# Fills, turns of the identity, the last tile, the first k's queue and the exponential of an attention and expert kernel

### Which function is being tuned?

```python
# q, k, v: (4, 12, 448, 64); x: 1792 tokens of 768; everything f32
q_n, k_n = rmsnorm(q, g_q), rmsnorm(k, g_k)
scores = q_n @ k_n.T / sqrt(64)
attn = exp(scores - scores.max(-1)); attn /= attn.sum(-1) + 1e-9
x = (attn @ v), heads side by side                  # (1792, 768)
x = relu(x @ w_in)**2 @ w_out                       # d_ff 2048
e = argmax(x @ w_gate)                              # one of 8 experts for each token
out = p[e] * sigmoid(x @ w_output_gate)[e] * (relu(x @ w1[e]) @ w2[e])   # 768 x 1024, 1024 x 768
```

### What does the change do?

The exponential of a head becomes one instruction over all four banks of scores, which waits for both halves of the scores and counts for two. The first head's k is loaded from ScalarE's queue. Of the six fills of operands with constants, four move from GpSimd to VectorE. TensorE turns the identity 112 times, not 96, into another bank, and 14 times more behind the first rows. In the last tile ScalarE scales one half of the output and VectorE the other.

```diff
--- before.py
+++ after.py
@@ -438,7 +438,8 @@
                 own, _ = half(r)
                 sp.dma_start(v_ones[r][:, :, own], v_rows[ds(i, 1)].rearrange("a p t d -> (a p) t d")).then_inc(v_loaded[r], 16)
 
-            load_qk(0, 0)
+
+            sp.dma_start(qk_raw[0][:, 0], q_rows[0]).then_inc(qk_loaded[0], 16)
             load_qk(0, 1)
             with nc.allow_non_contiguous_dma("gains, once"):
                 for c, g in enumerate((g_q, g_k)):
@@ -521,9 +522,8 @@
                 pool.memset(v_ones[r][:, :, half(r)[1]], 1.0).then_inc(ones_set, 1)
             pool.memset(ones_c[:], 1.0).then_inc(tri_set, 1)
             pool.wait_ge(ident_set, 3)
-            for r in range(3):
-                pool.memset(q_ml[r][:].bitcast(F32), 0.0).then_inc(const_set, 1)
-                pool.memset(k_oh[r][:].bitcast(F32), 1.0).then_inc(const_set, 1)
+            pool.memset(q_ml[0][:].bitcast(F32), 0.0).then_inc(const_set, 1)
+            pool.memset(k_oh[0][:].bitcast(F32), 1.0).then_inc(const_set, 1)
 
             def inverse_rms(u, m):
                 i, r = 6 * u + m, m % 2
@@ -655,6 +655,8 @@
 
         @block.scalar
         def _(act):
+            act.dma_start(qk_raw[0][:, 1], k_rows[0]).then_inc(qk_loaded[0], 16)
+
             def square(u, m):
                 i, r = 6 * u + m, m % 3
                 act.wait_ge(qk_loaded[r], 32 * (2 * u + m // 3 + 1))
@@ -662,12 +664,12 @@
                     act.wait_ge(sums_sq, i)
                 act.activation(sq[:, :, :, 0:D], qk_raw[r][:], ACT.Square).then_inc(squared, 1)
 
-            def exp_half(u, m, c):
+            def exponentials(u, m):
                 i, r = 6 * u + m, m % 3
-                act.wait_ge(scored, 2 * i + c + 1)
-                if c == 0 and behind(u, m, 3):
+                act.wait_ge(scored, 2 * i + 2)
+                if behind(u, m, 3):
                     act.wait_ge(weighed, i - 2)
-                act.activation(prob[r][:, 2 * c:2 * c + 2], score[:, 2 * c:2 * c + 2], ACT.Exp).then_inc(exped, 1)
+                act.activation(prob[r][:], score[:], ACT.Exp).then_inc(exped, 2)
 
             def high_q(u, m):
                 i, r = 6 * u + m, m % 3
@@ -719,9 +721,7 @@
                 if there(u, m - 2):
                     read_head(u, m - 2)
                 if there(u, m):
-                    exp_half(u, m, 0)
-                if there(u, m):
-                    exp_half(u, m, 1)
+                    exponentials(u, m)
                 if there(u, m + 3):
                     high_q(u, m + 3)
                     high_k(u, m + 3)
@@ -907,10 +907,16 @@
                     high_w2(e, c)
                 with act.Fori(first, end) as n:
                     tile(n)
-            scale_sums(all_tiles(act))
+            n = all_tiles(act)
+            act.wait_ge(tile_done, n + 1)
+            act.wait_ge(y_stored, 16 * n + 16)
+            act.activation(y[:, 0:HALF], banks[:, SUM, 0:HALF], ACT.Copy, scale=scales[:, ds(n, 1)]).then_inc(y_set, 1)
 
         @block.vector
         def _(dve):
+            for r in (1, 2):
+                dve.memset(q_ml[r][:].bitcast(F32), 0.0).then_inc(const_set, 1)
+                dve.memset(k_oh[r][:].bitcast(F32), 1.0).then_inc(const_set, 1)
             dve.memset(empty_row[:], 0.0).then_inc(fill_set, 1)
             dve.wait_ge(fill_set, 1)
             dve.memset(empty_row[:, DM + 1:DM + 2].bitcast(I32), FAR).then_inc(fill_set, 1)
@@ -1243,7 +1249,10 @@
                     low_w2(e, c)
                 with dve.Fori(first, end) as n:
                     tile(n)
-            set_numbers_of(all_tiles(dve))
+            n = all_tiles(dve)
+            set_numbers_of(n)
+            dve.wait_ge(tile_done, n + 1)
+            dve.tensor_scalar(y[:, HALF:DM], banks[:, SUM + 1, 0:HALF], scales[:, ds(n, 1)], None, ALU.mult).then_inc(y_set, 1)
 
         @block.tensor
         def _(pe):
@@ -1482,10 +1491,14 @@
                 return mm
 
 
-            with pe.Fori(0, 12) as _:
-                for _ in range(8):
-                    pe.transpose(banks[:, 7, 0:P], ident[:], ident[:])
+            def keep_busy(n):
+                for _ in range(n):
+                    pe.transpose(banks[:, SUM, 0:P], ident[:], ident[:])
+
+            with pe.Fori(0, 14) as _:
+                keep_busy(8)
             turn_rows(0)
+            keep_busy(14)
             pe.wait_ge(table_set, 4)
 
             def tile(e, n):
```

### What does the profiler show before the change?

How to read it: one execution, slowest core, us unless ns; L and a number is a source line. 1 busy time by engine, 2 the same in 40 slices (tenths; PEclk the granted TensorE clock), 3 DMA queues, 4 the chain that set the end, 5 groups by cost and what they waited for, 6 DMA issues and landing times.

```text
span 1153.7 us, 17965 instructions
## 1 busy us (share of the span) xinstructions
PE 1129.1 (98%) x5648; PEld 959.1 (83%) x5649; DVE 637.7 (55%) x970; ACT 622.4 (54%) x1020; POOL 431.6 (37%) x361
## 2 busy tenths in 40 slices
PE   7999999999999999999999999999899999999997
PEld 6666666666699999999999999999799988898996
DVE  6788888888455536554564534334514286133550
ACT  5888888888544443553345434444135375243461
POOL 6444555454345423435344522223103036103321
PEclk9999999999999999999999999999899999999999
DMA  3243222223333332234233344531536189116611
GB/s 74 64 128 88 60 60 56 53 57 91 94 110 110 110 113 93 97 109 158 82 109 102 112 161 166 181 119 49 194 142 246 55 316 362 68 55 265 254 41 55
DMA packets 118698, 140.17 MB, mean 121 GB/s; under 512 B 30739, under 2 KB 90643, under 8 KB 118656
## 3 DMA queue, kind: packets, MB, share of 16 engines
q1 hardware_dynamic: 113264, 120.81, 31.7%
q0 software_dynamic: 2800, 11.71, 2.7%
q10 hardware_dynamic: 2592, 7.12, 2.0%
HBM read 124.74 MB, written 16.17 MB: 122 GB/s over the span
## 4 chain that ended last, share of the span: by engine, by line
PE 88%; ACT 4%; DVE 3%; issue 2%; DMA 1%; ACTq 1%; SPq 0%; POOL 0%; DVEq 0%; POOLq 0%
PE banks L1308 13%; PE banks L1480 9%; PE banks L1412 7%; PE banks L1416 7%; PE banks L1419 7%; PE banks L1353 7%; PE banks L1354 7%; PE banks L1355 7%; PE banks L1293 3%; PE banks L1294 3%; PE banks L1270 3%; PE banks L1464 3%; PE banks L1466 3%; PE banks L1465 3%; ACT w_hi L812 2%
## 5 line engine op out<-in xcount | busy, mean ns | idle before, releaser
L574 POOL TENSOR_TENSOR wout_lo<-w_raw,wout_hi 128x768 fp32r<-128x768 f32 x64 | 119.3, 1864 | 270.4 <-ACT wout_hi L754 264.2
L1308 PE MATMUL banks<-prob,v_ones 112*128 112x448 f32 x384 | 167.9, 541 | 0.7 <-ACT even_raw L701 0.7
L999 DVE TENSOR_TENSOR g_raw<-g_raw 128x448 f32<-128x448 f32 x64 | 53.4, 835 | 166.0 <-ACT g_raw L764 165.9
L1412 PE MATMUL banks<-g_hi,wout_lo 128*128 128x448 f32 x384 | 144.2, 375 | 0.0
L1353 PE MATMUL banks<-xhi,win_lo 128*128 128x448 f32 (+1 forms) x384 | 141.2, 368 | 1.1 <-DVE logits L1042 1.1
L1419 PE MATMUL banks<-g_hi,wout_hi 128*128 128x448 f32 x384 | 142.0, 370 | 0.0
L1416 PE MATMUL banks<-g_lo,wout_hi 128*128 128x448 f32 x384 | 142.0, 370 | 0.0
L1354 PE MATMUL banks<-xlo,win_hi 128*128 128x448 f32 (+1 forms) x384 | 140.5, 366 | 0.0
L1355 PE MATMUL banks<-xhi,win_hi 128*128 128x448 f32 (+1 forms) x384 | 140.5, 366 | 0.0
L533 POOL TENSOR_TENSOR rrms<-ssq,neg_half 112x8 f32<-112x8 f32 x48 | 78.6, 1638 | 123.0 <-DVE ssq L933 123.0
L949 DVE TENSOR_REDUCE maxima<-banks 112x2 f32<-112x896 f32 x96 | 103.7, 1080 | 2.3 <-PE banks L1270 0.8
(11 more groups left out here) (175 smaller groups left out, 2400.3 us busy)
## 6 DMA issues: line engine op xcount, KB each, us to landing
w_raw<-in_moe_w_in_dram SPq DMA_DIRECT2D x64, 384.0 KB, 4.0
w_raw<-in_moe_w_out_dram SPq DMA_DIRECT2D x64, 384.0 KB, 4.5
w_raw<-in_moe_w_dram SPq DMA_DIRECT2D x64, 384.0 KB, 7.6
w_raw<-in_moe_w_dram SPq DMA_DIRECT2D x48, 512.0 KB, 5.8
xrow<-sorted_rows ACTq DMA_DIRECT2D x18, 386.0 KB, 3.3
qk_raw<-in_q_dram SPq DMA_DIRECT2D x48, 112.0 KB, 2.4
qk_raw<-in_k_dram SPq DMA_DIRECT2D x48, 112.0 KB, 2.3
v_ones<-in_v_dram SPq DMA_DIRECT2D x48, 112.0 KB, 2.6
```

What stands on the lines that cost most here:

```text
L574: pool.tensor_tensor(wout_lo[c % 2][:], w_raw[c % RAW][:, 1], wout_hi[c % 2][:].bitcast(F32), ALU.subtract).then_inc(w_out_low, 1)
L1308: mm = pe.matmul(weigh, v_ones[r][:, t], prob[m % 3][:, t], start=(t == 0), stop=(t == TB - 1))
L1412: pe.matmul(acc, wout_lo[r][:, cols], g_hi[r][:], start=(c == 0), stop=False)
```

### How fast was the old version?

| what | value |
|---|---|
| time, median of 3 (lowest to highest) | 1154.77 us (1153.33 to 1155.95) |
| profiled execution: its time, its span | 1155.37 us, 1153.7 us |
| PE, ACT, DVE, POOL busy | 98%, 54%, 55%, 37% of the span |
| chain that ended last | PE 88%, ACT 4%, DVE 3%, issue 2% |
| from 20 to 300 us (heads) | PE busy 278.12 of 280.00, ACT 241.16, DVE 231.16 |
| last four of POOL's six fills | 4.24 to 5.94 us; its first inverse root starts at 5.92 |
| first tile, half clock | matmuls start from 829.49 to 835.21 |
| rows of the first tile | TensorE turns them at 826.68, its operand's low half ends at 829.44 |

### What happened to the run time?

The edit hardly moved the run time (-0.21%).

| | before | after |
|---|---|---|
| time, median of 20 runs (lowest to highest) | 1155.77 us (1152.93 to 1158.06) | 1152.98 us (1150.61 to 1154.53) |
| span of the profiled execution | 1153.7 us | 1150.1 us |

The ratio after to before is 0.9979 (95% interval 0.9973 to 0.9986): 2.4 us faster by the ratio, 3.6 us in this one pair of profiles. The largest piece of the difference lies at the first expert tile, the rest is spread over the execution, and with 4 to 5 us between the fastest and the slowest run of each kernel, no single trace stands for all. A turn is a transposition on TensorE, that is a matmul with the identity. The rows are the tokens of an expert tile; the hidden rows are what the expert's first matrix makes of them, and they are turned for the second.

A forecast was written before the change was run, and what follows sets the result against it. The prediction took the kernel to be bound by TensorE nearly everywhere, busy for 98% of the span. Its terms summed as 1154.8 - 0.7 - 2.6 - 0.5 + 0.2 = 1151.2 us, range 1148.8 to 1154.2.

The forecast's parts named there:

- the first heads: At the start: first k's issue on another queue and four fills fewer on GpSimd bring head 0's q forward, 0.7 us won.
- the turns of the identity: Ahead of the first expert tile: more turns fill TensorE's gaps and keep its clock full, 2.6 us won.
- the last tile: At the end: the two scalings, 1.05 us on one engine, run side by side on two, 0.5 us won.
- the exponential: In each head: one later instruction ends just where ScalarE's next work starts; 0 to +1 us in all, likely +0.2.
- The strongest way to the other side: In each of 48 heads a later exponential delays the scaled q by 0.2 us, adding 9.6 us; chance of slower 0.08.

The follow-up runs named there:

- the first four kernels: Kernels with the turns alone, all but the turns, the exponential alone, and two exponentials put back; beside them the kernel before took 1154.61 us (median of 35).

### Why was the prediction right, and where it was off?

The forecast was a gain of 3.6 us: 0.7 in the first heads, 2.6 at the turns of the identity, 0.5 in the last tile, 0.2 lost to the exponential. Measured were 1152.98 against 1155.77 us, by the ratio 2.4 us less (0.9979, interval 0.9973 to 0.9986), that is 0.21%, at the edge of what the forecast called no difference (0.2%, with a chance of 0.20). The direction was right and the main cause was named; the size was half again too large. The one term with a price to pay, the exponential, came out about neutral as forecast, but by luck: two effects that were not foreseen cancel.

**The main cause of the gain is TensorE's clock in the first expert tile.** Before, TensorE had no matmul for 2.1 us ahead of the tile's rows and 1.9 us behind them, and the granted clock from 828 to 836 us was 0.57, that is for the most part the 1.2 of its two levels, 1.2 and 2.4 GHz. The stretch from the tile's first matmul to its first turn of hidden rows took 8.99 us. With turns of the identity in those gaps the clock was 1.00 and the stretch 6.24 us. These turns alone, put into the kernel before, took 1.6 of the 2.4 us off (ratio 0.9986, 0.9977 to 0.9994) and brought the stretch to 6.27 us; with all of the change but them the stretch was back at 8.83 us, and 1.2 us (0 to 2.3) were won by the rest. Taking away only the 14 turns behind the rows gave 7.90 us, with matmuls of 0.63 us among those of 0.40. The five kernels with those 14 took 6.24 to 6.28 us in this stretch, the five without 8.99, 8.83, 8.78, 7.90 and 6.23. So the turns behind the rows matter, and in the one pair of traces where nothing else differs they bring 1.66 us. How many of the 16 extra turns ahead are needed stays open: the trace with 14 behind and 96 ahead has a short gap ahead of the rows (0.93 us), and with one as short (0.87 us) even a kernel without the 14 kept the full clock. The Trainium skill, "TensorE: Matmul & The Clock Gate", section "What's actually happening", says that the clock has these two states and is chosen by how busy the engine has been of late; by that rule, the traces agree.

**The largest term, 2.6 us won at the turns of the identity, measured 1.6 us by itself (0.7 to 2.7).** The interval still holds the forecast, but the traces show two reasons for less. The size of the clock's price was right (2.5 to 2.75 us where it was paid in full), its frequency and a side cost were not. First, the price was not always paid before: a kernel with the old 96 turns, in which just the first heads' part was changed, had the tile at full clock (6.23 us), in an execution in which the clock had been low in the stage ahead (0.63 from 802 to 816 us) and the turns therefore ended later, 0.9 us before the rows. Its 1.94 us without a matmul behind the rows were the same as before. Second, the forecast had 16 more turns fill idle time only. In three of the five traces with 112 turns ahead they outlasted the wait: from the rows' arrival to the tile's first matmul it was 3.42, 3.26 and 3.37 us instead of the 2.83 of the other two and of all five traces with 96, so 0.4 to 0.6 us were given back. From the router's first matmul to the tile's first turn of hidden rows it was 35.01 us before and 33.20 after, 33.30 with the turns alone, but 34.96 in a kernel with the same turns and a low clock in the router's stage. With 96 ahead and 14 behind the kernel took 1153.63 us, ratio 0.999 (0.9981 to 0.9999), so a better time from fewer turns is not shown.

**The first heads: 0.7 us forecast, 0.55 us seen at the first scores in the pair of profiles, and no measurable gain in the time.** The forecast said that the third head's square, which waits for its data, holds the scaled q of head 0, and the first scores do start 10.0 to 10.1 us behind that q in all ten profiles. The square came at 8.73 to 9.10 us with the first k on ScalarE's queue, at 9.25 to 9.63 without. What the forecast left out is TensorE's own order: 48 warm-up matmuls stand ahead of the first head's turn, on which the same q depends, and they took 7.1 to 8.5 us from one profile to another. Where they took 7.13 to 7.56 us the square set the start, where they took 7.70 to 8.45 us (five profiles of ten) the turn did. First scores started at 19.46 to 20.43 us in the seven profiles with this part, at 19.97 to 20.66 in the three without. The four fills taken from GpSimd won nothing in any of them: its result was ready 0.7 to 0.9 us earlier, but the old 8.72 us was ahead of even the earliest turn (8.74). This part alone gave a ratio of 1.0 (0.999 to 1.001).

**The exponential: 0.2 us lost forecast; nothing shown in the time, out of two effects that were both unforeseen.** Within the heads the reading held: 1.67 us in place of 1.73, ending just where ScalarE's next work starts, and no pace lost. At the last head 0.7 us are lost, because ScalarE's read of the head before stands behind the late exponential and three casts, and TensorE's last weighing waits for it: 1.37 us idle in place of 0.71. Splitting the last head's exponential alone took the idle time back to 0.71 us and the heads from 284.50 to 283.82 us. And some 0.7 us are won among the experts: from the first tile's to the last tile's first turn of hidden rows, the four kernels with two exponentials in the loop over heads took 301.07 to 301.36 us, the six with one took 300.37 to 300.69. Why is not shown. With the exponential alone changed the kernel took 1154.74 us against 1154.61, ratio 0.9999 (0.9989 to 1.001).

**The last tile: 0.5 us forecast, 0.47 us seen.** From the last turn of hidden rows to GpSimd's step behind the scalings it is 7.95 or 7.96 us in the six kernels whose two scalings run on two engines, 8.42 or 8.43 in the four with both on ScalarE.

**The strongest way to the other side did not come.** It was that a late exponential costs 0.2 us in every head. With 47 of 48 exponentials single the heads took 283.82 us, with all double 283.88 and 283.68.

In the pair of profiles the parts add up, from before to after: first scores -0.55, heads +0.62, from there to the router's matmuls -0.56 (498.84 us against 499.40; eight other kernels had 498.5 to 499.0, so this looks like scatter), to the rows' arrival +0.35 (low clock in that stage), to the tile +0.59, tile -2.75, experts -0.79, end -0.47: -3.56 us. That is more than the 2.4 us of the ratio; the -0.56 is probably chance, and the tile's -2.75 is not to be had in every execution.

### What carries over to other kernels?

A stretch in which TensorE waits ahead of dense work costs twice, in the wait and in the clock behind it. Matmuls without use belong in the last such gap too, right before the dense work, and those ahead of a transfer should be few enough that they do not outlast it, also when the clock was low before them. When one instruction replaces two that overlap with their producer, look at the last round of the loop, where nothing stands behind it to hide its later end, and at the order of the engine's other work there. A gain of an engine in a filling pipeline is worth nothing while another engine's own order holds the next step. And one trace of each kernel can't price a part when executions differ by more than the part is worth.

### What did the runs show of the hardware that was not expected?

- The clock differs from execution to execution. Over the whole execution the mean granted clock of the kernel before was 0.989 to 0.995; of its 35 runs beside the first four kernels, the seven at 0.991 took 1156.0 us on average and the eight at 0.995 took 1154.0 us.
- In the stage of the router's matmuls, which no kernel here changes, the granted clock from 802 to 816 us was 0.88 in three profiles, 0.76 in four and 0.63 or 0.64 in three, and from the first of its matmuls to the first turn of the identity it took 10.5, 12.0 to 12.1 and 13.6 to 13.7 us. The rows arrived 23.2 to 23.4, 23.5 to 24.5 and 25.1 to 25.4 us behind that first matmul. As there is one profile of each kernel, it is open whether this is chance: 0.88 came in three of the four kernels with the old turns of the identity and in none of the six with changed ones, though these turns come later.
- ScalarE idles before its first cast for a new expert, with nothing in the profile that releases it: 9.3 or 9.4 us over seven changes in all four kernels with two exponentials in the loop over heads, 7.9 or 8.0 us in all six with one, though that loop has ended 500 us earlier. Its program is shorter by an instruction per head step, and the DMA table of the profile's page has 19 packets of instructions on one queue in all four of the former and 18 in all six of the latter. The cause was not isolated. The Trainium skill, "Runtime: NRT & Kernel Launch", section "Instruction fetch mechanics", says that a taken branch out of the fetched pages makes the engine fetch its target by DMA before it goes on, which would fit; no run here moved the code alone.
- Twice in ten profiles, in the two kernels with the new fills and two exponentials, the clock fell to 0.72 from 19 to 25 us, as the heads' dense work began. Why only there, or whether by chance, is open.
